# Linear attention and two gated layers on one core: other release points for the first block's loads, another order behind its levels

## What was changed

The first block's later loads (padded v, weights 4 and 5, and what follows) are issued after the fourth level instead of the fifth. Its state product reads the padded v tiles, and the norm, which overwrites one of them, waits for it; the plain v of block 0 is no longer loaded, and v of block 1 takes its place in the queue. Transposing k and copying it move behind the squares and sums. The three dummy matmuls behind each of six levels of the first block are left out. The splits of the weights are dealt out anew (9 to 6 high and 6 to 5 low parts before the first step). w is loaded ahead of the second half of r, VectorE's first doubling of w moves behind its first masked copy, and GpSimd builds block 1's tree after x_lo of block 0.

```diff
               sums=(19, 21), s_update=22, mean=22, inverse=23, newton=25, norm=27, split=28, bonus=33)
-FIRST = dict(diag=(9, None), r_flat=(None, None), k_token=17, kt_copy=(19, 19), attend=16, evict=(17, 18),
+FIRST = dict(diag=(9, None), r_flat=(None, None), k_token=19, kt_copy=(21, 21), state=22, attend=16, evict=(17, 18),
              sums=(None, None), s_update=29, mean=18, inverse=20, newton=22, norm=24, split=25, bonus=29)
 LATER = 1
+FETCH_LEVEL = 3
 SECOND_DIAG = 11
...
-WARM_FIRST, WARM_LEVEL, WARM_TAIL, WARM_BETWEEN = 16, 3, 0, 8
+WARM_FIRST, WARM_LEVEL, WARM_TAIL, WARM_BETWEEN = 16, 0, 0, 8
 CONSTS = C + T + NM * T // 2
...
-EARLY_HI = {0: (0, 1, 2, 3), 14: (4,), 15: (5,), 21: (6,), 30: (7, 8)}
-EARLY_LO = {13: (0, 1, 2, 3, 4, 5)}
-FIRST_HI = {0: (9, 10), 1: (11,), 2: (12,), 5: (13,), 6: (14,), 7: (15,), 8: (16,), 9: (17,)}
-FIRST_LO = {0: (6, 7), **{j: (j + 7,) for j in range(1, NSTEPS - 7)}}
+EARLY_HI = {0: (0, 1, 2, 3), 17: (4,), 19: (5,)}
+EARLY_LO = {13: (0, 1, 2, 3), 28: (4,)}
+FIRST_HI = {0: (6, 7), 1: (8, 9), 2: (10,), 5: (11, 12), 6: (13,), 7: (14, 15), 8: (16,), 9: (17,)}
+FIRST_LO = {0: (5,), 1: (6,), 2: (7,), 3: (8,), 4: (9, 10), 5: (11,), 6: (12, 13), 7: (14,), 8: (15,), 9: (16,),
+            10: (17,)}
...
                     if q == 0 and half == 0:
+                        sp.dma_start(ww, w_t[q]).then_inc(w_in, 16)
                         sp.wait_ge(zeroed, 1)
...
                       .then_inc(r_in, 16)
-                if q == 0:
-                    sp.dma_start(ww, w_t[q]).then_inc(w_in, 16)
...
             def load_v(q):
-                if q:
+                if q > 1:
                     sp.wait_ge(y_done, chunk_n(q - 1, B - 1))
...
             sp.wait_ge(w_in, 16)
+            sp.wait_ge(r_in, 32)
             for s in range(RAW_SLOTS - 2):
...
             sp.dma_start(gcol[:], g_col).then_inc(g_in, 16)
-            sp.wait_ge(lev_done, level_n(0, NM - 1, B - 1))
+            sp.wait_ge(lev_done, level_n(0, FETCH_LEVEL, B - 1))
             for part in range(2):
...
                 raw_load(s)
-            load_v(0)
+            load_v(1)
             load_wr(1)
...
             load_k(1)
-            raw_load(RAW_SLOTS + 3)
-            load_v(1)
-            for s in range(RAW_SLOTS + 4, NSTEPS):
+            for s in range(RAW_SLOTS + 3, NSTEPS):
                 raw_load(s)
...
+                if q == 1:
+                    pool.wait_ge(xlo_done, KD)
                 pool.wait_ge(w_in, 16 * (q + 1))
...
             pool.wait_ge(k_upd, update_n(0, NL - 1, B - 1))
-            pool.wait_ge(y_done, B)
+            pool.wait_ge(u_done, B)
             nc.gpsimd.memset(place["flat"][ROWB // 2:ROWB], 0.0).then_inc(pool_set, 1)
...
             last.then_inc(ku_first, 1)
-            dve.wait_ge(w_in, 16)
-            double_products(nc.vector, LEVELS[0]).then_inc(tree_done, 1)
-
             def split_lo(n):
...
                     dve.wait_ge(w_in, 16 * (q + 1))
+                    if q == 0:
+                        double_products(nc.vector, LEVELS[0]).then_inc(tree_done, 1)
                 if li and c == 0:
...
                         dve.wait_ge(g_in, 16)
+                        dve.wait_ge(u_done, B)
                         for c in range(B):
...
                 pe.wait_ge(kt_copied, chunk_n(q, B - 1))
-                if q == 0 and c == 0:
-                    pe.wait_ge(v_in, 16)
                 for h in range(H):
...
                     at = (c * PAIRS + p) * D
-                    last = nc.tensor.matmul(a_ps[1][rows, at:at + D], ktok[:, c, p, rows],
-                                            vv[:, c, h * D:(h + 1) * D], start=True, stop=True)
+                    o, v = a_ps[1][rows, at:at + D], vv[:, c, h * D:(h + 1) * D]
+                    if q == 0 and p < KD:
+                        v = v_wide[0][:, c, p, half, 0:D]
+                    elif q == 0:
+                        o = o.rearrange("p (k f) -> p k f", k=KD)
+                        v = v_wide[1][:, c, :, half, D:ROWB]
+                    last = nc.tensor.matmul(o, ktok[:, c, p, rows], v, start=True, stop=True)
                 last.then_inc(u_done, 1)
...
                 if c == 0:
-                    pe.wait_ge(v_in, 16 * (q + 1))
+                    pe.wait_ge(v_in, 16 * q)
                     pe.wait_ge(ms_read, q)
...
                         first_sum(c)
+                if q == 0 and k == plan(q)["state"]:
                     for c in range(B):
                         state_product(q, c)

```

## What the kernel has to compute

```python
# attention, for every token t (r, k, v, w: 2 x 8 x 768 x 48, u: 8 x 48)
cur = einsum('bhd,bhe->bhde', u * kt, vt)
y[:, :, t] = einsum('bhd,bhde->bhe', rt, state + cur)
state = wt[..., None] * state + einsum('bhd,bhe->bhde', kt, vt)
# first layer: x is y as 1536 x 384; w_gate, w_val 384 x 1536, w_out 1536 x 384
xn = x / sqrt(mean(x * x, -1) + 1e-6) * rms_g
x = (silu(xn @ w_gate) * (xn @ w_val)) @ w_out
# second layer
out = ((x @ w_a) * (x @ w_b)) @ w_out2
```

## The kernel as it stood

| | |
|---|---|
| median of 3 runs | 578.91 us (578.01 to 579.50) |
| the profiled execution | 579.63 us, its span 577.8 us |
| TensorE busy (PE) | 553.9 us, 96% of the span |
| VectorE, ScalarE, GpSimd busy | 299.7, 234.7, 101.1 us |
| mean granted TensorE clock | 0.994 |
| in the chain that ended last | PE 78%, DVE 11%, issue 4%, ACT 4%, DMA 2% |

### One profiled run, no edit

One profiled execution on the slowest core, in us unless ns is written; L12 is line 12 of the kernel. 1 busy time (PEld: TensorE's weight loads), 2 busy tenths in 40 slices (PEclk: granted clock), 3 DMA queues, 4 the chain that ended last, 5 costly groups with the idle time before them and its releaser, 6 DMA issues.

```text
span 577.8 us, 13917 instructions
## 1 busy us (share of the span) xinstructions
PE 553.9 (96%) x5966; PEld 487.6 (84%) x5966; DVE 299.7 (52%) x557; ACT 234.7 (41%) x509; POOL 101.1 (17%) x132
## 2 busy tenths in 40 slices
PE   8877999999999999999999999999999999999997
PEld 7766898898989888988899998888888888888885
DVE  6959867965693769367735677321232212312211
ACT  2663656175336535543653566212232221322122
POOL 6824330540153025103400000000000000000000
PEclk9989999999999999999999999999999999999999
DMA  7592350121002110210004700000001000010001
GB/s 204 178 249 82 92 120 3 36 47 49 7 31 60 36 34 3 61 35 4 2 8 193 299 2 1 0 1 0 1 0 56 1 1 0 2 54 1 0 1 54
DMA packets 10765, 29.03 MB, mean 50 GB/s; under 512 B 1776, under 2 KB 4688, under 8 KB 9936
## 3 DMA queue, kind: packets, MB, share of 16 engines
q1 hardware_dynamic: 10304, 27.57, 15.5%
q10 hardware_dynamic: 400, 0.58, 0.4%
HBM read 25.29 MB, written 2.36 MB: 48 GB/s over the span
## 4 chain that ended last, share of the span: by engine, by line
PE 78%; DVE 11%; issue 4%; ACT 4%; DMA 2%; POOL 0%; DVEq 0%; ACTq 0%; POOLq 0%
PE g_ps L1077 8%; PE v_ps L1077 8%; PE g_ps L1078 7%; PE g_ps L1079 7%; PE v_ps L1079 7%; PE v_ps L1078 7%; PE o_ps L1083 7%; PE o_ps L1077 4%; PE o_ps L1079 4%; PE o_ps L1078 4%; PE o_ps L1084 3%; PE a_ps L958 2%; DVE arena L742 2%; DMA arena<-k_t 2%; DVE diag L762 2%
## 5 line engine op out<-in xcount | busy, mean ns | idle before, releaser
L896 DVE TENSOR_TENSOR hid<-v_ps,hid 128x256 f32<-128x256 f32 (+1 forms) x108 | 55.4, 513 | 200.6 <-PE v_ps L1079 175.1
L696 ACT ACTIVATE h_both<-hid 128x256 fp32r<-128x256 f32 (+1 forms) x108 | 52.8, 488 | 171.8 <-DVE hid L896 171.5
L1077 PE MATMUL g_ps<-x_hi,w_hi 128*128 128x256 f32 (+1 forms) x324 | 105.4, 325 | 5.3 <-DVE x_lo L860 2.9
L1077 PE MATMUL v_ps<-x_hi,w_hi 128*128 128x256 f32 (+1 forms) x324 | 105.5, 326 | 0.0
L1078 PE MATMUL g_ps<-x_lo,w_hi 128*128 128x256 f32 (+1 forms) x324 | 103.4, 319 | 0.0
L1079 PE MATMUL g_ps<-x_hi,w_lo 128*128 128x256 f32 (+1 forms) x324 | 103.4, 319 | 0.0
L1078 PE MATMUL v_ps<-x_lo,w_hi 128*128 128x256 f32 (+1 forms) x324 | 103.3, 319 | 0.0
L1079 PE MATMUL v_ps<-x_hi,w_lo 128*128 128x256 f32 (+1 forms) x324 | 103.3, 319 | 0.0
L680 ACT ACTIVATE hid<-g_ps 128x256 f32<-128x256 f32 (+1 forms) x108 | 49.0, 454 | 126.3 <-PE g_ps L1079 125.9
L508 POOL TENSOR_TENSOR arena<-arena 112x256 f32<-112x256 f32 x82 | 76.0, 939 | 111.0 <-PE a_ps L958 93.9
L906 DVE TENSOR_TENSOR h_both<-hid,h_both 128x256 fp32r<-128x256 f32 (+1 forms) x108 | 59.9, 555 | 45.1 <-ACT h_both L696 44.8
(11 more groups left out here) (97 smaller groups left out, 687.5 us busy)
## 6 DMA issues: line engine op xcount, KB each, us to landing
x<-wts SPq DMA_DIRECT2D x18, 384.0 KB, 5.2
arena<-wts SPq DMA_DIRECT2D x6, 1152.0 KB, 11.9
arena<-w_t SPq DMA_DIRECT2D x6, 448.0 KB, 4.5
arena<-r_t SPq DMA_DIRECT2D x12, 192.0 KB, 3.7
arena<-v_s SPq DMA_DIRECT2D x6, 384.0 KB, 3.2
arena<-k_t SPq DMA_DIRECT2D x5, 448.0 KB, 5.4
out<-x SPq DMA_DIRECT2D x4, 384.0 KB, 3.4
arena<-v_first SPq DMA_DIRECT2D x2, 384.0 KB, 3.4
```

Source lines behind the costliest of these rows:

```text
L696: nc.scalar.activation(h_part(i, h_hi), hid[:, i % 2, 0:width(n)], ACT.Copy)\
L896: nc.vector.tensor_tensor(both, v_ps[:, 0:width(n)], both, ALU.mult).then_inc(hid_done, 1)
L1077: nc.tensor.matmul(o, w_hi[w][:, f], hi, start=start, stop=False)
```

## Measured

The edit cost 0.55% of the run time.

| | before | changed |
|---|---|---|
| median of 6 runs | 578.55 us (577.63 to 580.42) | 582.64 us (582.14 to 582.85) |
| ratio to before | 1 | 1.0055 (95% interval 1.0040 to 1.0071) |
| span of the profiled execution | 577.8 us | 580.8 us |
| mean granted TensorE clock | 0.994 | 0.982 |

The ratio says 3.2 us (0.0055 x 578.55), the spans of the two profiled executions 3.0 us, the medians of the table 4.1 us. A trace shows one execution each.

A forecast was written before the change was run, and what follows sets the result against it. It took the first 45 us to be bound by the wait for block 1's k load and ScalarE's work behind it: -2.0 - 1.5 + 0.8 + 0.5 = -2.2 us, so 576.7 us, 8 times in 10 between 573.8 and 579.2.

The forecast's parts named there:

- An earlier gate is worth nothing, as TensorE has finished it before k lands.: First 45 us: the landing of block 1's k and ScalarE's work behind it count, not the first gate; gain zero.
- The backlog of loads starts 2.2 us sooner.: Load queue after the fourth level: padded v released about 2.2 us sooner, k's issue behind the sums, so 2 us counted.
- Two splits leave the path, 1.5 us.: ScalarE behind the k load, before the first gate is read out: two weight splits leave the path, saving 1.5 us.
- The levels start 1 us later, of which 0.5 us shows.: Kernel start: w ahead of r's second half, r lands about 8.5, levels start about 1 us later; 0.5 us lost.
- The dummies give little, because GpSimd paces the levels.: First block's levels: GpSimd, busy 4.00 of 4.00 us, paces the dummies, so they give little; no term in the sum.
- The case named for the other side: First attend and sums double at low clock without dummies, k issued some 4 us later: 580.0 us; chance of slower 0.12.
- One split comes back, 0.8 us.: Second step, where VectorE and ScalarE are loaded: one of the two weight splits returns, 0.8 us given back.

## Looking back

### Why the prediction was wrong

Forecast were 576.7 us and a kernel 0.4% faster; measured were 582.64 us against 578.55 and a ratio of 1.0055.

**The main cause.** The change took the load of block 1's k off the path, and the way from the landing of r to the first gate became the path, after the same change had made it longer. The first gate product started at 36.63 us before and at 40.97 us after, 4.3 us later; the k load, which had hidden what happened there, no longer hid any of it. Block 1's first level started 1.7 us later than before (1.3 us were left of it at block 1's attend), and 1.2 us more went to a late load of block 2. Three edits made the losses; for the first two this is shown by undoing them, for the third by moving the load that it made late:

- w loaded ahead of r's second half. r landed at 8.63 us, and the first level started at 8.68 in place of 7.19. With w put back behind r alone the ratio fell from 1.0055 to 1.0007, 2.8 us, and the span of the profiled execution by 1.7 us.
- no dummies behind the levels. The granted clock was 0.50 from 14 to 31 us and again from about 37.8 to 41.2; the attend took 4.36 us in place of 2.84, and the dummies ahead of the first gate 3.66 in place of 2.05. How the missing dummies bring on the second fall is not shown. With them put back alone the ratio fell to 1.0008 (2.7 us); with the loads already put right they still gave 0.24%, from 1.0003 to 0.9979. A stop of TensorE (1.35 us, last section) left block 1's first level as well when they were put back; what part of the 2.7 us it is was not separated.
- the weight splits dealt out anew. The last weight load waited for a low part that was done only at 76.3 us, and block 2's w, behind it in the queue, was issued at 76.76 us in place of 70.05. GpSimd's tree then ran beside VectorE's state update, whose two multiplications took 2.29 us in place of 1.11. With block 2's loads alone moved ahead, the ratio fell to 1.0031 (1.4 us).

With all three undone the kernel took 578.19 us, ratio 0.9979: the rest of the change is worth about 1.2 us (0.0021 x 579.6; the interval of the ratio, 0.9961 to 0.9997, allows 0.2 to 2.3). With the two loads put right and the dummies left out it took 579.89 us, ratio 1.0003: so, undone in this order, the loads account for the loss that was measured, and the missing dummies for what the rest would have gained. Undone one at a time the pieces overlap and do not sum to the loss.

Point by point:

- *An earlier gate is worth nothing, as TensorE has finished it before k lands.* This is the step that failed. It was read from the kernel before and kept for the one after. There, k landed at about 38.3 us, ahead of the first gate (40.97), ScalarE's scaling of k waited for no load, and block 1's first level stood right behind the gate and value products.
- *The backlog of loads starts 2.2 us sooner.* It did not: the padded v was issued at 20.35 us, before at 19.98. The release was moved up by a level, but the level itself came later. The landing of k, for which 2 us were counted, did come 1.6 us sooner (about 38.3 in place of 39.86), but by another way: k was issued 5.5 us later and took 4.0 us in place of 11.12. It was no longer on the path.
- *Two splits leave the path, 1.5 us.* They left it, and the first gate was read out at 42.45 us in place of 42.97; the path had moved, so the gain did not count.
- *The levels start 1 us later, of which 0.5 us shows.* The mechanism was right, the size was not: the first level came 1.49 us later, and with w put back block 1's first level came 1.73 us sooner, so nothing ahead of it had absorbed any.
- *The dummies give little, because GpSimd paces the levels.* True of most of the levels once the dummies are out and, within the noise, of the old order: with only the dummies left out, the kernel before took 1.0016 of its time (0.9997 to 1.0035), and its attend started at 25.00 us in place of 24.95. It left out what runs behind the levels. The case named for the other side had the low clock through the attend and put it at 580.0 us. It fell short, as it stood without the late r and the late load of block 2, and it too kept the load of k on the path: k was issued later, as that case had it, but landed sooner. The sums, which were to double, took what they took before (0.94 and 0.83 us for their two groups; the clock was back at 1.00).
- *One split comes back, 0.8 us.* The new deal of the splits did cost, but through the queue of loads: the 1.4 us of block 2 above.

Not tried: the norm's new wait for the state product (2.14 us idle on VectorE) taken away by itself. From the end of the attend to the first gate the kernel took 8.84 us before and 9.05 after, with 1.6 us of the latter in slow dummies. With the loads put right and the dummies back it took 7.62 us; the old order without the dummies took 7.10. Which order is the shorter one there is not shown.

The Trainium skill's page "SBUF — State Buffer" (Who interferes with whom) states that a VectorE instruction with two SBUF inputs contends with a GpSimd instruction that reads SBUF, and that one with at most one, outside VectorE's two-port modes, does not. The trace agrees: beside GpSimd's tree the two multiplications, both of whose inputs are in SBUF, took 2.29 us in place of 1.11, and the two additions behind them, with one input in PSUM, took 1.12 us with and without it. With block 2's loads issued sooner, so that the tree was built ahead of them, the two multiplications took 1.12 us.

### What to carry to other kernels

When a change removes the wait that ends last, follow the second-longest chain as the change leaves it, with every delay that the same change puts on it: delays that were free behind the old wait then count in full. A dummy matmul is priced by what runs after it at the lower clock on the path, not by the stage it stands in. A load moved to a later release also holds up everything behind it in its queue, here the loads of the next block, and can make two engines collide 40 us later. Nor does the time of issue alone say when a load lands: the same load of k took 11.12 us when issued at 28.74, with a DMA share of 1.03 over 28 to 32 us, and 4.0 us when issued at 34.25, with 0.57 over 36 to 40 us.

### What was not expected of the hardware

At the lower clock the small matmuls of the levels slowed less than the clock (32 of them 0.46 us at the full clock, 0.65 at half), the attend's 128x128 ones nearly as the clock did (24 of them 1.53 and 2.80 us).

TensorE stopped in the middle of a group of matmuls with no releaser in the trace, at a place that goes with the dummies. In the five profiled programs without the dummies behind the levels it stopped for 1.35 to 1.70 us inside block 1's first level, behind the 28th of the same 32 matmuls (1.35 us in the changed kernel). In the two that had the dummies put back into the changed kernel it stopped behind the tenth of the same 16 matmuls of the sixth level: 2.41 us with the dummies alone, 1.58 us with the loads put right as well. The kernel before stopped at neither place. (Shorter stops, of 0.40 to 0.69 us, are left aside.) The packets in the traces point to the loading of instructions: in all seven cases a packet of 16 KB in the DMA queue that the profile calls "instruction" ended 1.27 to 1.45 us before TensorE went on (in the changed kernel it was in flight from 44.31 to 45.28 us, and TensorE went on at 46.62). Other such packets passed with no stop, and no run changed this, so the cause is not shown.
